# Residual subtractions of the spatial-gating block moved from VectorE to GpSimd

**Trace summary.** How to read it: one execution, slowest core, us unless ns; L and a number is a source line. 1 busy time by engine, 2 the same in 40 slices (tenths; PEclk the granted TensorE clock), 3 DMA queues, 4 the chain that set the end, 5 groups by cost and what they waited for, 6 DMA issues and landing times.

```text
span 524.2 us, 10566 instructions
## 1 busy us (share of the span) xinstructions
PE 498.7 (95%) x4432; PEld 466.1 (89%) x4432; DVE 268.0 (51%) x543; ACT 252.6 (48%) x646; POOL 70.4 (13%) x91
## 2 busy tenths in 40 slices
PE   4888999999989999999999999999999999999997
PEld 3678988899978999888999988988999899989997
DVE  3865956638846469556389226635034502541040
ACT  4857855438645277454488156326112622262111
POOL 4693003300023100033000021001000200020000
PEclk9979999999999999999999999999999999999999
DMA  8791001350002610014800100000100020002002
GB/s 269 249 365 45 0 1 38 93 235 2 1 2 81 236 48 0 1 43 122 275 1 1 40 2 2 0 1 23 68 1 1 1 91 1 2 0 91 1 0 91
DMA packets 15587, 33.10 MB, mean 63 GB/s; under 512 B 1330, under 2 KB 4402, under 8 KB 14772
## 3 DMA queue, kind: packets, MB, share of 16 engines
q1 hardware_dynamic: 13284, 28.22, 15.6%
q10 hardware_dynamic: 2256, 4.21, 2.3%
HBM read 27.71 MB, written 4.72 MB: 62 GB/s over the span
## 4 chain that ended last, share of the span: by engine, by line
PE 87%; ACT 4%; DMA 3%; DVE 3%; issue 2%; POOL 1%; SPq 0%; ACTq 0%; DVEq 0%
PE dense L354 63%; PE dense L539 11%; PE x_ps L401 4%; PE pt_ps L388 3%; ACT vp L594 3%; PE score L375 3%; PE score L369 2%; DMA vp<-w_out 1%; DVE negmax L773 1%; DMA vp<-v_rows 1%; DMA qk<-q_t 1%; POOL vrstd L1044 0%; DVE qk L903 0%; DVE wr L878 0%; DVE bias L777 0%
## 5 line engine op out<-in xcount | busy, mean ns | idle before, releaser
L354 PE MATMUL dense<-ar,wr 128*128 128x288 f32 x1152 | 163.2, 298 | 2.8 <-issue 2.8
L354 PE MATMUL dense<-xr,wr 128*128 128x288 f32 x1152 | 156.9, 297 | 2.6 <-ACT tmp L620 2.2
L354 PEld LDWEIGHTS dense<-ar,wr 128*128 128x128 f32 x1152 | 154.5, 188 | 5.3 <-issue 3.9
L354 PEld LDWEIGHTS dense<-xr,wr 128*128 128x128 f32 x1152 | 154.5, 189 | 3.6 <-ACT tmp L620 2.4
L822 DVE SCALAR_TENSOR_TENSOR tmp<-tmp,taps 128x576 f32<-128x576 f32 x64 | 53.5, 837 | 28.7 <-ACT tmp L626 27.4
L1007 POOL TENSOR_TENSOR vp<-vp,recip 128x512 f32<-128x512 f32 x36 | 37.4, 1040 | 183.2 <-DVE recip L798 183.2
L539 PE MATMUL dense<-wr,ar 128*128 128x288 f32 x448 | 60.2, 295 | 0.0
L539 PEld LDWEIGHTS dense<-wr,ar 128*128 128x128 f32 x448 | 59.7, 188 | 0.0
L594 ACT ACTIVATE vp<-score,bias 128x128 f32<-128x128 f32 x128 | 45.3, 366 | 27.1 <-DVE bias L777 26.8
L354 PE MATMUL dense<-wr,xr 128*128 128x512 f32 (+1 forms) x240 | 55.3, 390 | 0.0
L354 PEld LDWEIGHTS dense<-wr,xr 128*128 128x128 f32 (+1 forms) x240 | 42.3, 177 | 11.6
(11 more groups left out here) (75 smaller groups left out, 463.2 us busy)
## 6 DMA issues: line engine op xcount, KB each, us to landing
vp<-v_rows SPq DMA_DIRECT2D x36, 256.0 KB, 2.9
out_t<-vp SPq DMA_DIRECT2D x16, 288.0 KB, 2.1
qk<-k_t SPq DMA_DIRECT2D x3, 1152.0 KB, 7.4
qk<-q_t SPq DMA_DIRECT2D x3, 1152.0 KB, 9.3
x2keep<-w_in ACTq DMA_DIRECT2D x2, 1024.0 KB, 6.6
qk<-w_in SPq DMA_DIRECT2D x1, 2048.0 KB, 8.1
x2keep<-w_out ACTq DMA_DIRECT2D x1, 1280.0 KB, 7.3
vp<-w_spatial_t SPq DMA_DIRECT2D x1, 1152.0 KB
```

What stands on the lines that cost most here:

```text
L354: last = mm(dst, stationary(a, t), moving(c, t), start=(t == 0 and n == 0), stop=(t == (of or len(tiles)) - 1 and n == 2))
```

**Starting point.**

- median of 3 executions: 527.38 us
- lowest, highest: 525.97, 528.96 us
- profiled execution, its time: 525.97 us
- its span: 524.2 us
- TensorE matmul busy: 498.7 us, 95% of the span
- VectorE busy: 268.0 us, 51%
- ScalarE busy: 252.6 us, 48%
- GpSimd busy: 70.4 us, 13%
- mean granted TensorE clock: 0.993 of full

**Computes.**

```python
def _moe2_ref(x, w_in, w_spatial, b_spatial, w_out) -> np.ndarray:
    h = np.maximum(x @ w_in, 0.0)
    d_ff = h.shape[-1]
    u, v = (h[..., :d_ff // 2], h[..., d_ff // 2:])
    mu = np.mean(v, axis=-1, keepdims=True)
    var = np.mean((v - mu) ** 2, axis=-1, keepdims=True)
    v_n = (v - mu) / np.sqrt(var + 1e-06)
    v_s = np.einsum('ts,bsd->btd', w_spatial, v_n) + b_spatial[None, :, None]
    gated = u * v_s
    return (gated @ w_out).astype(np.float32)
```

**Modification.** The low parts `vn[1]` (four per sequence) and `uv[1]` (four per sequence) are subtracted on GpSimd, with the same operands. On GpSimd the subtraction of `v` tile `m - 1` comes behind the power of tile `m`. On VectorE the `x2` splits and gate products now simply alternate, and the wait of a gate product for an earlier low part is left out for the first two tiles of each sequence. The tail tile's low part stays on VectorE.

```diff
--- vector engine, v_steps
-                    if 2 <= m <= ST:
-                        e = m - 2
-
-                        dve.wait_ge(vn_hi, ST * s + e + 1)
-                        vec.tensor_tensor(vn[1][:, e, :], v_norm[:, e % 2, :], vn[0][:, e, :].bitcast(F32),
-                                          ALU.subtract).then_inc(vn_lo, 1)
--- vector engine, gate_product and the order of calls
-                if n >= 2:
+                if d >= 2:
                     dve.wait_ge(uv_lo, n - 1)
...
-            def uv_low(s, d):
-
-                dve.wait_ge(uv_hi, GT * s + d + 1)
-                vec.tensor_tensor(uv[1][:, d, :], uv_raw[:, d % 2, :], uv[0][:, d, :].bitcast(F32),
-                                  ALU.subtract).then_inc(uv_lo, 1)
...
             for s in range(0, B - 1):
-                split_x2(s, 0)
                 for d in range(GT):
+                    split_x2(s, d)
                     gate_product(s, d)
-                    if d + 1 < KT:
-                        split_x2(s, d + 1)
-                    uv_low(s, d)
                 v_steps(s + 1)
             for d in range(GT):
                 gate_product(B - 1, d)
-                uv_low(B - 1, d)
--- GpSimd
             def v_steps(s):
                 for m in range(ST):
-                    rows = P if m < ST - 1 else TAIL
-
-                    pool.wait_ge(vvar_done, ST * s + m + 1)
-                    pl.tensor_tensor(vrstd[0:rows, m:m + 1], vvar[0:rows, m:m + 1], minus_half[0:rows, :],
-                                     ALU.pow).then_inc(vrstd_done, 1)
-
-            for s in range(0, B):
-                v_steps(s)
+                    if m < ST:
+                        rows = P if m < ST - 1 else TAIL
+
+                        pool.wait_ge(vvar_done, ST * s + m + 1)
+                        pl.tensor_tensor(vrstd[0:rows, m:m + 1], vvar[0:rows, m:m + 1], minus_half[0:rows, :],
+                                         ALU.pow).then_inc(vrstd_done, 1)
+                    if m >= 1:
+                        e = m - 1
+
+                        pool.wait_ge(vn_hi, ST * s + e + 1)
+                        pl.tensor_tensor(vn[1][:, e, :], v_norm[:, e % 2, :], vn[0][:, e, :].bitcast(F32),
+                                         ALU.subtract).then_inc(vn_lo, 1)
+
+            def uv_low(s):
+                for d in range(GT):
+
+                    pool.wait_ge(uv_hi, GT * s + d + 1)
+                    pl.tensor_tensor(uv[1][:, d, :], uv_raw[:, d % 2, :], uv[0][:, d, :].bitcast(F32),
+                                     ALU.subtract).then_inc(uv_lo, 1)
+
+            v_steps(0)
+            for s in range(0, B - 1):
+                uv_low(s)
+                v_steps(s + 1)
+            uv_low(B - 1)
```

**Effect.** Slower: a run takes 1.3% more time than it did.

The changed kernel took 534.54 us (median of 4 executions, 533.71 to 534.82) against 527.63 us before (525.97 to 528.96): ratio 1.0132, 95% interval 1.0114 to 1.0150. It is 6.9 us slower. The forecast was no change, 527.3 us.

What follows compares the result with a forecast made beforehand. The prediction took TensorE to bound the stage where the change acts. Its terms, -0.45 + 0.3 + 0.1 us, summed to about zero from 527.38 us, giving 527.3 us, range 525.9 to 528.7.

Steps and rivals of the forecast that it cites:

- TensorE bounds, freed vector time is worth nothing: From 330 us to the end: TensorE is 98.5% of the chain of waits, so vector time saved gains nothing by itself.
- the places: Three spots near the edge: first stage, gain 0.45 us; stages 1 to 3, cost 0.3 us; end, cost 0 to 0.3 us.
- the first pass: First stage, ScalarE's delayed u evacuation: one VectorE subtraction less ahead of the last v tile's variance, gain 0.45 us.
- The end of the kernel: GpSimd's subtraction of column tile 2 finishes at about 507.4, weights start at 507.61: just in time, cost 0 to 0.3 us.
- the later passes: Stages 1 to 3, power of tile 4 behind GpSimd's tile 2 subtraction: cost 0 to 0.2 us three times, say 0.3 us.
- The strongest way to slower: GpSimd and VectorE disturb each other, a subtraction takes 2.7 us, time 532 us; slower by over 0.5% had chance 0.08.

**Why the prediction was wrong.**

- **Main cause.** The forecast was no change (527.3 us); the kernel became 6.9 us slower because VectorE's normalise and GpSimd's subtraction of a v tile now start together, and the normalise is then held off until the subtraction is done. It took 0.55 us before and 1.43 us (median) after. The step that failed is the one that added up the waits from each engine's queue alone and left VectorE's normalise at its old length: the effect of GpSimd's work on it stood in the sum as nothing. Shown three ways: with the v subtractions back on VectorE and the others left on GpSimd the ratio to the kernel before is 0.9995; with a subtraction that nobody needs added to the kernel before at the same moment the time is 543.31 us and the normalises take 1.22 us in the mean, as after the change; with all 32 subtractions on GpSimd but none beside a normalise the time is 527.94 us against 528.26.
- **Right: TensorE bounds, freed vector time is worth nothing.** With TensorE 98.5% of the chain from 330 us to the end, taking 32 subtractions off VectorE bought nothing by itself, also in the kernel in which they did no harm. Where the changed kernel lost, TensorE was made to stop: 1.06 us once in a full cycle of 55.3 us.
- **Right: the places.** The prediction named the u evacuations (ScalarE's copies of `u` out of PSUM) of the first pass and the output copies of the next three as the spots near the edge. The loss came out there: 6.5 of the 6.9 us in these four passes. The end of the kernel was also right: the last output product started without a stop, since a subtraction of 576 columns took 1.43 us there, against 1.5 estimated, and was done 0.3 us ahead of the product's weights.
- **Wrong: the first pass.** The prediction took one subtraction out of VectorE's queue ahead of the tail's variance, and counted 0.45 us gained. What was put in is larger: four normalises in a row each grew by about 0.9 us. TensorE's stop went from 0.45 to 2.15 us, and the first pass from 27.11 to 30.31 us. Where no subtraction lies beside a normalise, with a third buffer, the first pass took 26.80 us: a gain of 0.3 us, within the spread of the executions.
- **Wrong: the later passes.** It asked only when GpSimd's queue would be free for the tail's power, and put the cost at 0 to 0.2 us. That sum treated the engines as independent. The queue was indeed free in time (the tail's power waited 0.42 us for its input); the input was late, behind a blocked normalise, and the tail's own normalise was blocked again (1.52 us). Cost: 1.10 us a cycle. The queueing that the prediction had in mind cost the changed kernel nothing. It can cost: when each subtraction is made to wait for a normalise, powers do wait for subtractions, and the kernel took 530.24 us, 2.0 us above the kernel before.
- **Named but given too little weight: the two engines disturb each other.** The strongest way to slower was this one, with the wrong victim. It had GpSimd's subtraction double to 2.7 us; in fact that stayed at 1.29 us, and the short VectorE instruction paid. A subtraction placed right behind the power that releases the normalise makes that collision certain, every time, not occasional. 532 us was priced for it, and 0.08 given to slower by over 0.5%. The price was also added up wrong: 1 us at the end and four times 1.3 us on 527.38 us make 533.6 us. That this comes near the measured 534.54 us is luck, since it counts delays that did not occur and leaves out the one that did.
- **Left out: the clock.** Of the first pass's 3.2 us, 1.5 us are not waiting: behind the stop of 2.15 us the granted clock was 0.79 in the mean over 8 us (2.4 GHz, then 1.2 GHz for some 3 us, then 2.4 GHz) and 48 matmuls took 8.15 instead of 6.64 us. Behind a stop of 1.19 us, in the kernel whose subtractions wait for a normalise, the clock stayed at 1.00, and the 48 took 6.64 us.

The Trainium skill, "SBUF — State Buffer", section "Who interferes with whom", says that VectorE in a two-port mode and GpSimd share a pair of SBUF ports under an exclusive lock: whichever starts first has it for its whole instruction, and the other blocks. By that rule a normalise that starts just behind a subtraction ends shortly after it, and the trace of the changed kernel agrees: 0.27 to 0.29 us behind in all 16 cases, with the subtraction at its usual 1.27 to 1.31 us. That is less than the 0.55 us of a normalise alone, so a part of it seems to pass while it is held off.

The Trainium skill, "VectorE: DVE Perf Modes", section "Mode 2×_2P — use both read ports for one tensor", says that single-source instructions between SBUF tensors can take that mode. The trace of the kernel before fits it: the high part of an x2 split (rounded on VectorE), one source and 576 columns, took 0.45 us, and its low part, with two sources, 0.76 us. That the normalise was in that mode is inferred from this, and it is not as fast: 0.55 us for 512 columns. No run changed its form alone, so that the two engines exclude each other is shown, and that it is by these ports is argued.

**What to carry to other kernels.**

Before work is moved to GpSimd, look at what VectorE starts on the same release: two engines that look idle enough by their busy shares can still exclude each other, and the one that starts second can pay for all that is left of the first: here 0.9 us, sixteen times, for a normalise of 0.55 us. Put the moved instruction behind the critical VectorE one, not beside it, and give the data one more buffer if the order needs it. Such a collision costs time only where something waits for its loser: with a third buffer and the v subtractions behind the normalises it hit other VectorE work, and the kernel took 527.94 us against 528.26. A stop of TensorE can cost more than its length, since the granted clock can fall behind it.

**What the runs showed of the hardware.**

- A VectorE instruction blocked by GpSimd is shown by the profile as busy, not as waiting: the normalise reads 1.43 us instead of 0.55, and its idle time before stays at about 0.74 us. The loss shows only in the mean length of a row.
- Not only one-source instructions are held off. In the kernel whose v subtractions wait for a normalise, VectorE's tail subtraction (L913, 64x512, both inputs in SBUF) took 1.44 us when it started 0.62 us into a GpSimd subtraction, and 0.69 us in the kernel before. It ended 0.54 us behind the subtraction, where the one-source normalises of the changed kernel ended 0.28 us behind theirs.
- The gate product, with one input in PSUM and one in SBUF, was not held off: in the changed kernel it started 1.05 us into a GpSimd subtraction that ended at 344.36 us, and kept its 0.76 us. The timeline of the changed kernel:

```profile
342.71 1.65 POOL L1042 TENSOR_TENSOR ar<-vp,ar 128x576 fp32r<-128x576 f32 x1 [16.18 <-ACT ar L738]
...
343.76 0.76 DVE L939 TENSOR_TENSOR vp<-dense,tmp 128x576 f32<-128x576 f32 x1 [0.69 <-PE dense L539]
```

- It works in the other direction too, for less: in the changed kernel a GpSimd subtraction of 576 columns took 1.64 us when VectorE's low part of an x2 split, two inputs, had started 0.40 us before it, and 1.43 us alone; the low part kept its 0.76 us. The order of the starts decides who pays: in the kernel whose v subtractions wait for a normalise, VectorE's one-source copy of the tail (L910, 64x512), started 0.04 us ahead of a GpSimd subtraction at 423.01 us, kept 0.42 us, and the subtraction took 1.52 us. The timeline of the changed kernel:

```profile
400.24 0.76 DVE L928 TENSOR_TENSOR xr<-x2keep,xr 128x576 fp32r<-128x576 f32 x1
400.64 1.64 POOL L1042 TENSOR_TENSOR ar<-vp,ar 128x576 fp32r<-128x576 f32 x1 [2.08 <-ACT ar L738]
...
408.10 1.43 POOL L1042 TENSOR_TENSOR ar<-vp,ar 128x576 fp32r<-128x576 f32 x1 [2.07 <-ACT ar L738]
```

- In the third block the granted clock fell to 0.50 behind TensorE's stops of 1.98 us (three of three; 0.76 in the mean over the 7.3 us behind one) and 2.15 us (0.79 over 8.0 us), and did not fall behind stops of 1.06 and 1.19 us.
